# Split wait for g_lo, layer 2's weights moved off GpSimd, half-array first convolutions, and a new load order in a fused convolution and two feed-forward layers

## The diff under test

TensorE waits for the second `g_lo` of a pair only where it is first read, half-way through the first of four groups of matmuls. The split of layer 2's weights goes from GpSimd to ScalarE (`hi`) and VectorE (`lo`), one quarter at each of four steps: 4 and 5 of the first tile, 0 and 2 of the second. `conv_rest` multiplies two taps at a time, one on each 64-row half of the array; ScalarE copies one half's sum, VectorE adds the other. The first load of `w_in_1` goes from ScalarE's queue, ahead of most of `x`, to SyncE's, behind `x`.

```diff
         def _(sp):
             def load_weights(n):
...
-                if n:
-                    load_w_in(sp, n)
+                load_w_in(sp, n)
...
         def _(pool):
...
-            steps_made = {4: 4, 5: 7, 6: 10, 7: 12}
-            for n in range(2 * quarters):
-                layer, q, b = n // quarters, n % quarters, n % 2
-                if n in steps_made:
-                    pool.wait_ge(g_ready, steps_made[n])
+            for n in range(quarters):
+                layer, q, b = 0, n, n % 2
...
             def conv_rest(t):
...
-                for k in range(taps):
-                    mm = nc.tensor.matmul(early_rest[t], taps_square[:, k, :], x_turn[:, 1, k:k + TILE],
-                                          start=k == 0, stop=k == taps - 1)
-                mm.then_inc(first_rest, 1)
+                if t:
+                    pe.wait_ge(rest_summed, t)
+                for k in low_taps:
+                    mm_0 = nc.tensor.matmul(early_rest[0], taps_square[low, k, :], x_turn[low, 1, k:k + TILE],
+                                            start=k == 0, stop=k == low_taps[-1])
+                    if k + len(low_taps) in high_taps:
+                        i = k + len(low_taps)
+                        mm_1 = nc.tensor.matmul(early_rest[1], taps_square[high, i, :], x_turn[high, 1, i:i + TILE],
+                                                start=k == 0, stop=i == high_taps[-1])
...
             def out_of_hidden(layer, j, n, before=None, first_use=False):
...
-                pe.wait_ge(g_lo_ready, n + 2)
+                pe.wait_ge(g_lo_ready, n + 1)
...
                     for f in range(PER_STEP * j, PER_STEP * (j + 2)):
+                        if i == 0 and f == PER_STEP * (j + 1):
+                            pe.wait_ge(g_lo_ready, n + 2)
...
         def _(sc):
+            def copy_early_rest(t):
+                sc.wait_ge(first_rest, 2 * t + 2)
+                if t:
+                    sc.wait_ge(in_split, 2 * t)
+                copy(conv[:, 1], early_rest[0], rest_copied)
...
+            def round_second_weights(q):
+                for (raw, hi, lo), loaded, part in zip(second_weights(q), (raw_in_loaded, raw_out_loaded), (3, 1)):
+                    sc.wait_ge(loaded[q % 2], part * DMA * ((quarters + q) // 2 + 1))
+                    copy(hi, raw, second_hi)
...
                     nonlinear(layer, j, base + k)
+                    if peeled and t == 1 and steps + k in second_steps:      # second_steps = (4, 5, steps, steps + 2)
+                        round_second_weights(second_steps.index(steps + k))
...
-            load_w_in(sc, 0)
...
             round_in_main(0)
+            copy_early_rest(0)
+            round_in_rest(0)
             copy_x_main(1)
-            round_in_rest(0)
...
                 nonlinear(0, j, j)
+                if j in second_steps:
+                    round_second_weights(second_steps.index(j))
                 round_g(0, j, j)
...
         def _(ve):
+            def sum_early_rest(t):
+                ve.wait_ge(rest_copied, t + 1)
+                nc.vector.tensor_tensor(conv[:, 1], early_rest[1], conv[:, 1], ALU.add).then_inc(rest_summed, 1)
...
+            def low_second_weights(q):
+                for i, (raw, hi, lo) in enumerate(second_weights(q)):
+                    ve.wait_ge(second_hi, 2 * q + i + 1)
+                    nc.vector.tensor_tensor(lo, raw, hi.bitcast(F32), ALU.subtract).then_inc(weights_ready[1], 1)
...
             low_main(0, early_main[0], in_rounded, in_split, 0)
+            sum_early_rest(0)
             turn_x(1, 0)
-            conv_steps(1, range(2))
-            low_rest(0, early_rest[0], in_rounded, in_split, 0)
+            low_rest(0, conv[:, 1], in_rounded, in_split, 0)
             turn_x(1, 1)
-            conv_steps(1, range(2, 5))
+            conv_steps(1, range(5))
...
                 make_g(0, j, j)
+                if j in second_steps:
+                    low_second_weights(second_steps.index(j))
                 low_g(j, j)
```

More of the change, by code:

```diff
@@ L153, in conv_ffn_ffn @@
         first_hi = sem("first_hi")
-        weights_ready = sem("weights_ready")
+        weights_ready = [sem(f"weights{n}_ready") for n in (1, 2)]
+        second_hi = sem("second_hi")
         x_loaded = [sem("x_main_loaded"), sem("x_rest_loaded")]
@@ L159, in conv_ffn_ffn @@
         first_rest = sem("first_rest")
+        rest_copied = sem("rest_copied")
+        rest_summed = sem("rest_summed")
         first_cross = sem("first_cross")
@@ L189, in conv_ffn_ffn @@
         early_main, early_rest = (py[:, 0], py[:, 2]), (py[:, 1], py[:, 3])
+        low_taps, high_taps = range((taps + 1) // 2), range((taps + 1) // 2, taps)
         squares = mid.rearrange("p a (k c) -> p (a k) c", c=P)
@@ L198, in copied_before @@
         def copied_before(t):
-            return 0 if isinstance(t, int) and t == 0 else N_COPIED * t - 1
+            return 3 * t if isinstance(t, int) and t < 2 else N_COPIED * t - 2
         def mid_low(t):
@@ L208, in mid_squares, with second_weights @@
             return conv if isinstance(t, int) and t == 0 else raw_in[:, 0]
+        def second_weights(q):
+            cols, blks = slice(q * q_cols, (q + 1) * q_cols), slice(q * q_blocks, (q + 1) * q_blocks)
+            hi, lo = slice(0, channels), slice(channels, 2 * channels)
+            w_in, w_out = win[1], wout[1]
+            return ((raw_in[:, q % 2], w_in[:, 0:4:2, cols], w_in[:, 1:4:2, cols]),
+                    (raw_out[:, q % 2], w_out[:, blks, hi], w_out[:, blks, lo]))
+        second_steps = (4, 5, steps, steps + 2)
         block = ctx.enter_context(nc.Block())
@@ L237, in load_weights @@
                 if n >= 2:
-                    sp.wait_ge(weights_ready, W_PARTS * (n - 1))
-                if n:
-                    load_w_in(sp, n)
+                    sp.wait_ge(weights_ready[(n - 2) // quarters], W_PARTS * ((n - 2) % quarters + 1))
+                load_w_in(sp, n)
                 rows = w_out[q * q_cols:(q + 1) * q_cols, :].rearrange("(c p) d -> p c d", p=P)
@@ L301, in _ @@
             nc.gpsimd.memset(square, 1.0).then_inc(square_ready, 1)
[L302 to L306, removed]
+            pool.wait_ge(square_ready, 1)
+            done = 1
+            for half in (low, high):
+                view = square[half, :].rearrange("p (a c) -> p a c", a=2)
+                for sign in (1, -1):
+                    pool.wait_ge(square_ready, done)
+                    nc.gpsimd.affine_select(out=view, in_=view, compare_op=ALU.is_ge, fill=0.0, base=0,
+                                            pattern=[[0, 2], [sign, REST]],
+                                            channel_multiplier=-sign).then_inc(square_ready, 1)
+                    done += 1
+            pool.wait_ge(square_ready, 5)
             pool.wait_ge(taps_ready, 1)
@@ L329, in _ @@
                 nc.gpsimd.tensor_tensor(wi[:, 1:4:2, cols], raw_in[:, b], wi[:, 0:4:2, cols].bitcast(F32),
-                                        ALU.subtract).then_inc(weights_ready, 1)
+                                        ALU.subtract).then_inc(weights_ready[0], 1)
                 pool.wait_ge(raw_out_loaded[b], DMA * (n // 2 + 1))
@@ L352, in into_hidden_a @@
                 if first_use:
-                    pe.wait_ge(weights_ready, W_PARTS * (layer * quarters + j // q_steps) + 1)
+                    pe.wait_ge(weights_ready[layer], W_PARTS * (j // q_steps) + 1)
                 if split is not None:
@@ L378, in conv_rest @@
             def conv_rest(t):
-                pe.wait_ge(x_copied, (2, N_COPIED + 2)[t])
+                pe.wait_ge(x_copied, (2, 6)[t])
                 pe.wait_ge(x_turned, 2 * t + 2)
-                for k in range(taps):
-                    mm = nc.tensor.matmul(early_rest[t], taps_square[:, k, :], x_turn[:, 1, k:k + TILE],
-                                          start=k == 0, stop=k == taps - 1)
-                mm.then_inc(first_rest, 1)
+                if t:
[7 more added lines that the diff above has]
+                                                start=k == 0, stop=i == high_taps[-1])
+                mm_0.then_inc(first_rest, 1)
+                mm_1.then_inc(first_rest, 1)
             def first_of_hidden():
-                pe.wait_ge(weights_ready, 1)
+                pe.wait_ge(weights_ready[0], 1)
                 pe.wait_ge(in_split, 1)
@@ L431, in out_of_hidden @@
                     q = quarters - 1 if layer and j == 4 else j // q_steps
-                    pe.wait_ge(weights_ready, W_PARTS * (layer * quarters + q + 1))
-                pe.wait_ge(g_lo_ready, n + 2)
+                    pe.wait_ge(weights_ready[layer], W_PARTS * (q + 1))
+                pe.wait_ge(g_lo_ready, n + 1)
                 w, parts = wout[layer], 3 * n
@@ L436, in out_of_hidden @@
                     opens = j == 0 and i < 2
+                    if isinstance(n, int) and n == 0 and i == 0:
+                        pe.wait_ge(rest_summed, 2)
```

(14 more changed lines are left out.)

## The program it belongs to

```
# x: 4 x 4096 x 192; weight: 8 heads x 7 taps; w_in: 192 x 2048; w_out: 2048 x 192
w = exp(weight - max) / (sum + 1e-9)                # per head, over the taps
y = causal convolution of x with w over the 7 last tokens, 24 channels a head
h = y @ w_in_1;   y = (h - tanh(h)) @ w_out_1       # layer 1
h = max(y @ w_in_2, 0);   out = (h * h) @ w_out_2   # layer 2
```

## The kernel as it stood

| what | value |
|---|---|
| time, median of 3 runs (lowest, highest) | 2302.43 us (2302.23, 2303.97) |
| time of the profiled execution; its span | 2303.12 us; 2301.2 us |
| TensorE busy | 2270.7 us, 99% |
| VectorE busy | 1687.5 us, 73% |
| ScalarE busy | 1244.8 us, 54% |
| GpSimd busy | 56.3 us, 2% |
| `g_lo`, VectorE, line 712, mean of 512 | 1237 ns |
| TensorE busy from 1000 to 1080 us; 2090 to 2160 us | 79.77 of 80 us; 69.75 of 70 us |
| granted TensorE clock from 45 to 60 us; 66 to 74 us; 74 to 82 us | 1.00; 0.88; 1.00 |

### One profiled run, no edit

The page is one execution under the profiler, slowest core; times in us unless marked ns, Lnnn a source line. Parts: engine busy times, 40 slices in busy tenths (PEclk is TensorE's granted clock), DMA queues, the critical chain, the costliest instruction groups (busy, mean ns, idle before and its releaser), DMA issues.

```text
span 2301.2 us, 61041 instructions
## 1 busy us (share of the span) xinstructions
PE 2270.7 (99%) x25632; PEld 2058.8 (89%) x25632; DVE 1687.5 (73%) x1786; ACT 1244.8 (54%) x1511; POOL 56.3 (2%) x43
## 2 busy tenths in 40 slices
PE   8899999999999999999999999999999999999999
PEld 5799989998989998999898998899988999898998
DVE  5777777777777777777777777777777777777755
ACT  4455555555555555555555555555555555555554
POOL 6300000000000000000000000000000000000000
PEclk9999999999999999999999999999999999999999
DMA  6110111110110101111111101011010111010010
GB/s 140 43 33 17 32 32 28 20 31 17 32 32 16 32 16 32 32 23 25 22 26 32 32 16 32 16 32 32 18 30 17 31 32 29 19 32 17 22 24 15
DMA packets 310831, 66.56 MB, mean 29 GB/s; under 512 B 271888, under 2 KB 308752, under 8 KB 310800
## 3 DMA queue, kind: packets, MB, share of 16 engines
q1 hardware_dynamic: 310496, 65.57, 13.7%
q10 hardware_dynamic: 304, 0.52, 0.1%
HBM read 40.89 MB, written 25.17 MB: 29 GB/s over the span
## 4 chain that ended last, share of the span: by engine, by line
PE 84%; DVE 5%; issue 5%; ACT 4%; ACTq 0%; DMA 0%; DVEq 0%; SPq 0%
PE py L455 15%; PE py L453 15%; PE ph L360 12%; PE ph L358 11%; PE ph L373 9%; PE ph L371 8%; PE py L459 7%; PE py L457 6%; DVE g_lo L712 2%; DVE g L703 2%; ACT g_hi L529 2%; ACT a_hi L529 1%; ACT a_rest L529 1%; PE py L383 1%; DVE raw_out L762 1%
## 5 line engine op out<-in xcount | busy, mean ns | idle before, releaser
L453 PE MATMUL py<-wout,g_hi 64*128 64x384 f32 x4096 | 1182.3, 355 | 10.4 <-DVE g_lo L712 9.2
L455 PE MATMUL py<-wout,g_hi 64*128 64x384 f32 x4096 | 1182.3, 355 | 0.0
L457 PE MATMUL py<-wout,g_lo 64*128 64x192 f32 x4096 | 1010.6, 247 | 0.0
L459 PE MATMUL py<-wout,g_lo 64*128 64x192 f32 x4096 | 1010.5, 247 | 0.0
L535 ACT ACTIVATE act<-ph 128x1024 f32<-128x1024 f32 x512 | 521.0, 1018 | 682.0 <-PE ph L373 345.8
L453 PEld LDWEIGHTS py<-wout,g_hi 64*128 64x128 f32 x4096 | 753.4, 184 | 29.0 <-issue 21.3
L459 PEld LDWEIGHTS py<-wout,g_lo 64*128 64x128 f32 x4096 | 768.0, 187 | 5.1
L457 PEld LDWEIGHTS py<-wout,g_lo 64*128 64x128 f32 x4096 | 768.1, 188 | 4.1
L455 PEld LDWEIGHTS py<-wout,g_hi 64*128 64x128 f32 x4096 | 753.4, 184 | 5.1
L712 DVE TENSOR_TENSOR g_lo<-g,g_hi 128x1024 fp32r<-128x1024 f32 x512 | 633.3, 1237 | 134.0 <-ACT g_hi L529 130.2
L705 DVE SCALAR_TENSOR_TENSOR g<-ph,act 128x1024 f32<-128x1024 f32 x256 | 312.7, 1222 | 216.4 <-ACT act L535 216.4
(11 more groups left out here) (107 smaller groups left out, 3668.6 us busy)
## 6 DMA issues: line engine op xcount, KB each, us to landing
x_squares<-in_x SPq DMA_DIRECT2D x256, 64.0 KB, 2.2
raw_in<-mid_dram SPq DMA_DIRECT2D x248, 64.0 KB, 2.3
mid_dram<-mid SPq DMA_DIRECT2D x32, 384.0 KB, 2.6
out_y<-raw_out SPq DMA_DIRECT2D x32, 384.0 KB, 2.7
raw_out<-in_moe_w_out SPq DMA_DIRECT2D x8, 384.0 KB, 4.5
raw_in<-in_moe_w_in SPq DMA_DIRECT2D x7, 256.0 KB, 3.4
raw_in<-in_moe_w_in SPq DMA_DIRECT2D x14, 128.0 KB, 3.7
conv<-mid_dram SPq DMA_DIRECT2D x8, 64.0 KB, 2.4
```

Source lines behind the costliest of these rows:

```text
L453: nc.tensor.matmul(py[:, c_0, 0:2 * channels], g_hi[low, s, toks_0], w[low, f, :], start=start, stop=False)
L455: nc.tensor.matmul(py[:, c_1, 0:2 * channels], g_hi[high, s, toks_1], w[high, f, :], start=start, stop=False)
L457: mm_0 = nc.tensor.matmul(py[:, c_0, 0:channels], g_lo[low, s, toks_0], w[low, f, 0:channels], start=False, stop=stop)
L459: mm_1 = nc.tensor.matmul(py[:, c_1, 0:channels], g_lo[high, s, toks_1], w[high, f, 0:channels], start=False, stop=stop)
```

## On the chip

The kernel now needs 1.1% less time.

The changed kernel took 2277.35 us (median of 5 runs, 2273.96 to 2279.13) beside 2302.23 us (5 runs, 2301.92 to 2303.97): a ratio of 0.989, with a 95% interval from 0.9875 to 0.9904. That is 24.9 us less; 18 were forecast. The profiled execution took 2279.13 us, its span is 2277.4 us.

A forecast was written before the change was run, and what follows sets the result against it. The prediction took TensorE to bound the kernel, busy 69.75 of 70 us in a steady tile, so only waits and start-up could shrink. Its terms, 7.5 + 4 + 1.9 + 1 + 2.7 + 2 - 1, about 18 us, gave 2284 us, range 2277 to 2291.

The forecast's parts named there:

- layer 2's weights: Start-up: without GpSimd's work beside VectorE, 4 us off TensorE's 5.1 us wait, 1.9 us of clock, 1 us from `g_lo`.
- steady gain: Steady tiles: TensorE's waits of about 0.25 us for the second `g_lo`, once a tile, should go.
- the split wait: TensorE's 32 waits for the second `g_lo` of a pair, 9.2 us in all: some 7.5 us should go.
- first convolutions: Start of the first two tiles: 8 of 14 passes remain, saving 2 us in the first and 2.7 in the second.
- 1.9 us of clock: Matmuls behind the 5.1 us wait: with a short wait TensorE's clock should hold, 1.9 us more.
- an earlier `g_lo`: Start-up: a slow `g_lo` near 42 us gives 1 us.
- the new work in the second tile: ScalarE and VectorE get about 2 us at each of four steps; 1 us of new waits charged in the second tile.
- The strongest way to a slower kernel: Matmul stream: 256 new waits break the overlap of weight loads, 0.15 us each, 38 us, ending near 2322 us; given little.

The follow-up runs named there:

- ScalarE's order mended: The changed kernel, but ScalarE splits the second quarter of the first weights behind the first tile's operands, not ahead of them: 2278.02 us, ratio 0.9889 to the kernel before.
- the variant that has none of them: The kernel before, its wait as it was, but VectorE makes the second `g_lo` of a pair ahead of the two sums: 2287.17 us, ratio 0.9931.

## Review

### Why the forecast had the direction and layer 2's weights, but only half of the steady gain and none of the convolutions' right

The forecast was 2284 us, 18 us less than before; measured were 2277.35 us, 24.9 less, at the low edge of the range of 2277 to 2291. That the time still touches the range is luck: the split wait and layer 2's weights were forecast at 13.4 us together and brought 25.3 when each was made alone, and 4.7 us forecast for the first convolutions, which never came, made up part of the gap.

**The main cause.** The split wait brings about two thirds of the 24.9 us: alone it took 16.9 us off the kernel before, and with the old wait put back the changed kernel kept a gain of 8.8. The split wait lets TensorE begin a group of matmuls on the first of two `g_lo` and asks for the second half-way through. In the kernel before it waited for both, and once a tile VectorE made two sums of 0.5 us ahead of the second. With the sums moved behind that `g_lo`, and TensorE's wait as it was, the kernel also took 16.1 us less.

**The step that failed: what one such wait costs.** The prediction took the idle time that the profile shows, 0.25 us a tile, and came to 7.5 us. A tile became 0.51 us shorter: some 15 us over 30 tiles, of the 16.9 that the split wait alone brought. The shown idle time begins at the shown end of the last matmul. The matmuls start 0.23 us apart, though, and are shown as 0.39 us long, so the last 0.16 us of each lie under the next one. Counted from start to start, the first matmul behind the wait came 0.42 us late, and the second start behind it another 0.11 us late. The row for this stood in the trace of the kernel before; the count was made from the wrong column. That the lead once gained would not be lost again, since the chain behind this wait starts from TensorE's own work, was right: the `act` of the two kernels drift apart by the same 0.51 us in every tile.

**Layer 2's weights: right, somewhat small.** Forecast were 4 us off the 5.1 us wait for `a_rest`, 1.9 us of clock and 1 us from an earlier `g_lo`, less 1 us for the new work in the second tile: 5.9 us. Moved alone from GpSimd to ScalarE and VectorE, the split of these weights took 8.4 us off. The starts of ScalarE's `act` split that up: 1.0 us from the earlier `g_lo`, 6.2 at the wait and its clock, and a further 1.1 in the second tile, where a loss had been forecast. (The matmuls behind that wait started 0.43 us apart in the kernel before, not 0.40 as the prediction read.) The new 2 us at each of four steps cost TensorE nothing visible, and `g_lo` no longer ran beside GpSimd (3.46 us at 56.63 us before, 1.23 us in its place after). `g_lo` was not merely slowed: GpSimd's subtraction ended at 59.01 us and `g_lo` at 60.09, 1.08 us later, nearly the length of a run of its own.

The Trainium skill ("SBUF — State Buffer", section "SBUF: two separate sides") says that VectorE and GpSimd share a pair of ports, and that one fully blocks the other when VectorE reads two operands from SBUF and GpSimd reads SBUF too. This trace agrees: the end of `g_lo` lies 1.08 us behind GpSimd's.

**The first convolutions and the load order: forecast 4.7 us, found none.** This is a second step that failed. It counted the matmul passes that fall away, 2 us of the first convolution and 2.7 of the second, and put the second's new sum on VectorE at nothing.

Of the first 2 us 0.35 were left at the first `act`. In the changed kernel VectorE was done with the first convolution at 12.46 us, 3 us earlier than before, but ScalarE stood until 15.06 us at the load of the next weights and rounded only then. TensorE waited 3.9 us and went on at half clock (granted 0.55 from 15 to 20 us, the level of 1.2 GHz), its matmuls 0.43 us apart instead of 0.23.

The 2.7 us of the second convolution did appear (its `act` was 3.3 us ahead), and were gone 13 us later. The new sum, 0.68 us, stands ahead of the `g_lo` of step 1. That `g_lo` began 0.20 us behind a GpSimd subtraction of layer 1's weights, took 3.26 us beside it and ended at 34.54 us; in the kernel before it began 0.39 us ahead of that subtraction, took 1.39 us and ended at 31.45. All four traces with the half-array convolutions have it 0.20 us behind, and all four without them have it ahead. That the sum tips the order is worked out from these rows; no run moved the sum. Behind its wait of 2.1 us for this `g_lo` TensorE's clock fell to 0.66 from 35 to 40 us.

With ScalarE's order mended TensorE came 0.7 us earlier to that `g_lo`, waited 2.9 us instead of 2.1, and the kernel took 2278.02 us; with the first weights load back in its old place it took 2278.39. The prediction had charged GpSimd's hold on VectorE to layer 2's weights only; layer 1's are still on GpSimd.

**The strongest way to a slower kernel did not come.** It was that 256 new waits would break the run of matmuls, at 0.15 us each, an estimate that no row showed. In the steady tiles TensorE is busy 80.00 of 80 us with them, and a tile is as short as in the variant that has none of them, 70.08 us in both.

**What stays open.** The first convolutions' own worth, with GpSimd out of the way, was not run. Nor was the spread of the changed kernel's times, 5 us against 2 us before, taken apart. Its start-up has half-clock stretches between 15 and 45 us, where the kernel before kept the full clock; one of them, worth about 1.8 us, was missing in the trace of the variant with the load put back. Whether it comes and goes from one execution to the next is not shown, as each kernel has one trace.

### What to carry to other kernels

Price a stall of TensorE from the start of the last matmul to the return of the usual spacing, and not by the idle time that the profile shows; a stall that is shown as 0.23 us cost 0.51 us here, and a loop multiplies it. A wait that recurs once per pass is worth tracing to what stands ahead of its producer: making `g_lo` ahead of two VectorE sums brought here what the split wait brought. When work in a start-up is made shorter, look for what the change puts on the other engines, and for the next thing that ends later than the work; here a new sum stood ahead of a `g_lo` that another engine then held up, and what was gained ahead of it was lost there and in the clock behind it.

### What the runs showed of the hardware that was not expected

A VectorE subtraction of two SBUF operands that starts with GpSimd's takes about the length of both: 3.46 us beside 2.39 (1.23 alone). The one that starts first is the one that isn't held. The `g_lo` of step 1 in the kernel before, and then in the changed one:

```profile
30.06 1.39 DVE L712 TENSOR_TENSOR g_lo<-g,g_hi 128x1024 fp32r<-128x1024 f32 x1
30.45 3.26 POOL L329 TENSOR_TENSOR win<-raw_in,win 128x1024 fp32r<-128x1024 f32 x1
```

```profile
31.08 2.37 POOL L344 TENSOR_TENSOR win<-raw_in,win 128x1024 fp32r<-128x1024 f32 x1
...
31.28 3.26 DVE L748 TENSOR_TENSOR g_lo<-g,g_hi 128x1024 fp32r<-128x1024 f32 x1
```

VectorE's `g`, which reads one of its operands from PSUM, took 2.36 us for two beside GpSimd's work at 24.92 us in the changed kernel, no more than elsewhere.

The two halves of the array ran apart where one had less to do. The half with three taps began its next work while the other half was still at its fourth tap:

```profile
26.28 0.79 PE L375 MATMUL ph<-a_hi,win 64*128 64x512 f32 x1
26.68 0.59 PE L400 MATMUL py<-x_turn,mid 64*128 64x512 f32 x1
26.91 0.39 PE L375 MATMUL ph<-a_hi,win 64*128 64x512 f32 x1
27.11 0.59 PE L400 MATMUL py<-x_turn,mid 64*128 64x512 f32 x1
27.13 0.80 PE L373 MATMUL ph<-a_hi,win 64*128 64x512 f32 x1
```

The half that was done (line 375) began the hidden layer 0.85 us before the other (line 373).
